# Attention and two MoE layers in one kernel: loads of the second pair and splits of w1 at another place in the order

## The edit

Four places are touched. The transfers of pair 1's values and of the first two pieces of w1 wait until pair 0's local values are done (semaphore s_pvl), and the load of pair 3's q and k stands behind one half of w3. In a pair on ScalarE the copies of the second and third group of transposes come first, then the cast of the fold, then the cast of the piece of w1. Before the loop ScalarE does the first pair's exponentials of the means after three more casts. On VectorE the maxima of pair 1 stand before the low part of the first fold, and the release of the banks of the values (s_olfree) before pair 1's normalization.

```diff
--- before.py
+++ after.py
@@ -392,9 +392,11 @@
             load_half(1, 0, 0)
             load_vw(0, 0)
             load_v4(0, 0)
-            next_qk(3, 1)
             sp.wait_ge(s_half, 2)
             load_half(1, 1, 1)
+            next_qk(3, 1)
+
+            sp.wait_ge(s_pvl, 1)
             load_vw(1, 1)
             load_v4(1, 1)
             load_w1(0, 0)
@@ -1147,21 +1149,21 @@
                     act.wait_ge(s_vm, PAIRS)
                     act.wait_ge(s_sl, PAIRS)
                     chunk_hi(0)
+                if ahead:
+                    copy_transposes(i + 1, (1, 2))
+                if fold and b == 1:
+                    fold_hi(n + 1, FOLD_BANK)
                 if piece:
                     piece_hi(i, b, n)
-                if fold and b == 1:
-                    fold_hi(n + 1, FOLD_BANK)
-                if ahead:
-                    copy_transposes(i + 1, (1, 2))
 
             w3_hi(0, 0)
             wo_hi(0)
             exp_local(0, 0)
             wo_hi(1)
-            exp_means(0, 0)
             wo_hi(2)
             wo_hi(3)
             w3_hi(1, 0)
+            exp_means(0, 0)
             for i in range(HK, KF):
                 wo_hi(i)
             fold_hi(0, 5)
@@ -1459,11 +1461,13 @@
                 wo_lo(i)
             norm_local(0, 0)
             norm_means(0, 0)
+            max_local(1, 1)
+            max_means(1)
             fold_lo(0, 5)
-            softmax(1, 1)
-            norm_means(1, 1)
             dve.wait_ge(s_foldfree, 1)
             nc.vector.sem_inc(s_olfree, 1)
+            norm_local(1, 1)
+            norm_means(1, 1)
             with dve.Fori(0, 2) as batch:
                 for hp in range(HP):
                     pair(batch * HP + hp, hp % 2, hp, batch)
```

## The program it belongs to

```python
# q, k, v: 4 x 8 x 576 x 64; x becomes 2304 x 512
q_d, k_d, v_d = means of 4 neighbouring rows                  # 144 rows
out_d = softmax(scale * q_d @ k_d.T) @ v_d
mask = abs(pos[:, None] - pos[None, :]) < 4
out_local = softmax(where(mask, scale * q @ k.T, -1e9)) @ v
x = repeat(out_d, 4) + out_local                              # heads side by side
x = ((x @ w1) * (x @ w2)) @ w3 @ w_out                        # d_ff 1024
for each of 8 experts:                                        # routed by argmax of x @ w_gate
    out[mask] = gate * (relu(x[mask] @ w1_e) @ w2_e)
```

## Baseline

| | |
|---|---|
| time, median of 3 runs | 698.15 us |
| the profiled execution: time, span | 697.72 us, 696.0 us |
| TensorE busy (matmul) | 672.0 us, 97% of the span |
| VectorE, ScalarE, GpSimd busy | 396.4, 266.4, 166.5 us |
| share of TensorE in the chain that ended last | 94% |

### Profiler output for the unedited kernel

The page is one execution under the profiler, slowest core; times in us unless marked ns, Lnnn a source line. Parts: engine busy times, 40 slices in busy tenths (PEclk is TensorE's granted clock), DMA queues, the critical chain, the costliest instruction groups (busy, mean ns, idle before and its releaser), DMA issues.

```text
span 696.0 us, 16104 instructions
## 1 busy us (share of the span) xinstructions
PE 672.0 (97%) x6029; PEld 609.0 (87%) x6030; DVE 396.4 (57%) x946; ACT 266.4 (38%) x596; POOL 166.5 (24%) x181
## 2 busy tenths in 40 slices
PE   6699999999999999999999999999999999999995
PEld 4588888899899899899899898887979999989894
DVE  7666776843147457367377288644728557356370
ACT  4455565642222213123122124325626655355340
POOL 3478876430000100100100302044030330312101
PEclk9799999999999999999999999999999999999998
DMA  8678977640310110200200440525556466375401
GB/s 285 185 194 237 249 223 199 148 127 0 122 47 1 28 17 0 34 11 0 45 0 0 126 186 16 153 59 191 168 174 238 154 224 238 105 252 178 136 27 39
DMA packets 45461, 83.82 MB, mean 120 GB/s; under 512 B 10858, under 2 KB 19052, under 8 KB 45296
## 3 DMA queue, kind: packets, MB, share of 16 engines
q1 hardware_dynamic: 40928, 72.26, 34.6%
q0 software_dynamic: 4496, 11.07, 5.0%
HBM read 73.83 MB, written 11.18 MB: 122 GB/s over the span
## 4 chain that ended last, share of the span: by engine, by line
PE 94%; DVE 2%; issue 1%; ACT 1%; DMA 1%; POOL 0%; SPq 0%; POOLq 0%; DVEq 0%
PE ps L820 29%; PE ps L939 16%; PE ps L931 15%; PE ps L862 14%; PE ps L702 6%; PE ps L765 3%; PE ps L727 2%; PE ps L748 2%; PE ps L777 2%; PE ps L717 2%; PE ps L744 1%; PE ps L921 1%; DVE w_s L1333 1%; PE ps L990 1%; DMA w_r<-in_w3t 1%
## 5 line engine op out<-in xcount | busy, mean ns | idle before, releaser
L820 PE MATMUL ps<-x_s,w_s 128*128 128x384 f32 x1152 | 201.8, 335 | 0.0
L820 PEld LDWEIGHTS ps<-x_s,w_s 128*128 128x128 f32 x1152 | 199.8, 188 | 0.6 <-issue 0.2
L939 PE MATMUL ps<-w_s,h_s 128*128 128x512 f32 x504 | 116.9, 391 | 0.9 <-DVE h_s L1333 0.9
L931 PE MATMUL ps<-x_s,w_s 128*128 128x256 f32 (+2 forms) x768 | 110.0, 303 | 3.0 <-issue 1.6
L931 PEld LDWEIGHTS ps<-x_s,w_s 128*128 128x128 f32 x768 | 108.4, 190 | 4.5 <-issue 3.3
L939 PEld LDWEIGHTS ps<-w_s,h_s 128*128 128x128 f32 x504 | 93.9, 188 | 20.3 <-DVE h_s L1333 1.1
L862 PE MATMUL ps<-w3o_s,h_s 128*128 128x512 f32 x432 | 101.0, 392 | 0.0
L862 PEld LDWEIGHTS ps<-w3o_s,h_s 128*128 128x128 f32 x432 | 80.4, 188 | 16.3
L1490 DVE CUSTOM_DVE_ANT_0 junk<-x_sb,wg 128x512 f32<-128x512 f32 x128 | 88.2, 689 | 4.1 <-DVE logits L1490 1.3
L1483 DVE TENSOR_TENSOR p_sb<-a_sb,ps 128x384 f32<-128x384 f32 x48 | 26.7, 555 | 110.1 <-ACT a_sb L1185 105.5
L1333 DVE TENSOR_TENSOR w_s<-e_raw,w_s 128x512 fp32r<-128x512 f32 (+1 forms) x96 | 81.1, 867 | 6.7 <-ACT w_s L1203 4.4
(11 more groups left out here) (149 smaller groups left out, 674.4 us busy)
## 6 DMA issues: line engine op xcount, KB each, us to landing
e_raw<-in_ew SPq DMA_DIRECT2D x16, 2048.0 KB, 8.4
qk_b<-in_qk SPq DMA_DIRECT2D x16, 582.0 KB, 5.8
v_b<-in_v SPq DMA_DIRECT2D x16, 288.0 KB
x_rows<-x_sb SPq DMA_DIRECT2D x18, 256.0 KB, 5.0
w_r<-in_w3t SPq DMA_DIRECT2D x16, 256.0 KB, 3.3
vw_b<-in_vwin SPq DMA_DIRECT2D x16, 240.0 KB, 4.0
vw_b<-in_vwin SPq DMA_DIRECT2D x16, 192.0 KB, 4.4
w_r<-in_wo SPq DMA_DIRECT2D x8, 256.0 KB, 7.0
```

Of the source, the lines that this page charges most:

```text
L820: mm = nc.tensor.matmul(ps[:, 2 * (f % 2) + w, 0:C], w_s[:, s, col:col + P], x_s[:, r, k, :], start=(k == 0 and n == 0), stop=(k == KD - 1 ...
L931: mm = nc.tensor.matmul(ps[:, f % 2, 0:width], w_s[:, s, k * FF + f * P:k * FF + (f + 1) * P], x_s[:, r, k, c0:c0 + width], start=(k == 0 ...
L939: mm = nc.tensor.matmul(ps[:, 4 + m, :], h_s[:, s, f, P * m:P * (m + 1)], w_s[:, r, col:col + D], start=(f == 0 and n == 0), stop=(f == KF ...
```

## Measured

New time over old: 1.0478, so slower.

The changed kernel takes 731.82 us (median of 4 runs, 730.58 to 733.17) beside 698.2 us for the kernel before: a ratio of 1.0478, 95% interval 1.0456 to 1.0500. It is 33.6 us slower; 16.1 us slower was forecast, and 731.82 lies outside the range given.

What follows compares the result with a forecast made beforehand. The prediction took TensorE, gapless in the attention pair loop, as the bound, with every wait landing on the end: 698.15 + 19.4 lost - 3.2 gained at the start = 714.3 us, range 709.5 to 719.5.

Steps and rivals of the forecast that it cites:

- the late cast of a piece of w1: Pair loop: ScalarE's cast behind the transpose copies starts TensorE's means of values at about 58.27 us, not 56.03.
- The size of a wait: TensorE's delay before a pair's means of values: 2.24 us, or 2.6 us in the four odd pairs with the fold's cast.
- the sum: Attention pair loop: waits in eight pairs, 4 x 2.24 + 4 x 2.6 = 19.4 us lost, each landing on the end.
- The gain at the start: Start of the kernel: 3.2 us gained, 2.5 us from TensorE's wait in pair 0 and 0.7 us from earlier splits.
- the gap of 4.22 us inside pair 0's local values: TensorE's unexplained wait in pair 0, taken for instructions loading behind the postponed transfers; 2.5 us given back.
- earlier casts: Start of the kernel: ScalarE's earlier splits of w_out bring perhaps 0.7 us.

## Looking back

### Why the prediction was right in its direction and wrong in its size

**The main cause: GpSimd's queue.** The forecast said that the late cast of a piece of w1 would delay the means of the next pair's values on GpSimd, and with them TensorE. That is shown. GpSimd works in the order of its program, and the low part of the piece stands ahead of those means. The new order on ScalarE alone, put into the kernel before, takes 733.79 us (ratio 1.0498, 1.0464 to 1.0533); the changed kernel with the old order back takes 697.12; and the changed kernel with the means ahead of the piece on GpSimd takes 695.94, though ScalarE keeps the changed order. The direction was right for the reason given.

**The size of a wait was right.** Forecast were 2.24 us in a pair without the fold's cast and 2.6 us in one with it; the trace of the changed kernel has 2.25 to 2.27 and 2.73 to 2.74. There are seven such waits, not the eight forecast, 17.7 us and not 19.4: in pair 1 a gap of 2.2 us, for which the profile shows no cause, took the wait's place. With ScalarE's order alone changed there are eight, 20.0 us together.

**The step that failed: the sum held only the waits.** The forecast let every microsecond that TensorE waits land on the end once. It took a turn (from one pair's means of values to the next) as the old one plus the wait, with every matmul at its old duration, and so put the cost of the clock at nothing. But behind each wait TensorE runs at the lower of its two clock levels: granted 0.50 from 125 to 129 us, and 0.77 and 0.79 over whole turns that had 1.00 before. The eight matmuls of the means of values take 1.23 us and not 0.71, and the half of the fold up to 5.16 us and not 3.0. A turn of 12.46 us is thus 7.58 of work, 2.25 of wait and 2.63 of clock. The Trainium skill, on the page "TensorE: Matmul & The Clock Gate" in its Part 1, says that the gate on this clock knows two states, half rate and full, and that activity releases the throttle; the 0.50 behind a wait and the 1.00 from 131.5 to 135 us agree.

That the missing half is the clock is shown by filling the wait. With 20 spare matmuls before the means of values of each pair in the loop the granted clock was 1.00 in the six turns from pair 2 to pair 8, and they took 61.1 us where the changed kernel takes 74.4, although the spare matmuls are themselves work. That is one run, but all six turns agree.

**The account.** From pair 1's to pair 8's means of values the changed kernel takes 124.74 - 38.05 = 86.7 us, with the old order put back 93.00 - 37.80 = 55.2: 31.5 us more, of which 17.7 are waits and the other 13.8 the lower clock (with the old order one of these turns, the first, ran in part at the lower clock too, so this is a difference). The next turn waits for nothing and still takes 10.45 us where it takes 7.59 with the old order: 2.9 more. Together 34.4 us, and the two medians differ by 34.7; the runs with the old order spread from 693.77 to 701.56 us, so that this fits so closely is partly luck. TensorE's busy time gives the same size without it: 688.9 us with the same instructions, 672.0 in the kernel before, 16.9 more. So the loss is about half waiting (17.7) and half clock (16.7).

**The gain at the start was too large a term.** Forecast were 3.2 us: 2.5 from the gap of 4.22 us inside pair 0's local values and 0.7 from earlier casts. All that the change does beside ScalarE's order in a pair, measured together by putting that order back, has a ratio of 0.9984 (0.9960 to 1.0009), so no gain is shown. The gap did shrink with the loads postponed, to 0.6 us in that run, and pair 0's means of values start 4.2 us earlier. But a gap of 2.4 us opened one pair later, and the lower clock behind it took more, until 1.3 us were left at pair 2. The forecast also named no cost of the later transfers: in that run the first piece of w1 lands at 33.23 us, and the work behind it on ScalarE and GpSimd lets pair 1's means of values start no sooner than 37.80 us, so at most 2.9 of the 4.2 us could have been kept even without the gap. Whether these gaps are the loading of instructions behind other transfers, as the forecast supposed, was not tried and stays open.

### What to carry to other kernels

Before an operation is put later on one engine, look at what stands behind its consumer in the next engine's queue: here pieces of w1 held up means that TensorE needed at once, though in the kernel before TensorE first used w1 at 136.7 us, some 45 us after the last piece was ready. In the kernel before, GpSimd ended these means 0.24 us ahead of TensorE's start on them; that was no slack, for the hand-over takes as long where TensorE does wait. If waits like these (2.25 to 2.74 us, one in each turn) fall on a TensorE that was busy throughout, price them with the matmuls behind them at the lower clock as well; here that doubled them. A late producer can also be made harmless by turning the consumer's queue round: with the means ahead of the piece the time was that of the kernel before, within the interval (ratio 0.9983, 0.9955 to 1.0012).

### What the runs showed that was not expected

Behind each of the seven waits of 2.25 to 2.74 us the granted clock was at its lower level, in a stage where TensorE was busy for 9.2 to 10.6 us of each turn of 11.5 to 13.4 us. With the wait cut to 0.36 us by the spare matmuls it stayed at 1.00.

The lower level outlasts the wait. From the means of values on, TensorE worked without a pause and still ran at 0.50 for 3.17 us behind one wait and for 6.26 us behind another (the changed kernel: window, its length, busy us and instructions of PE, PEld, DVE, ACT and POOL, the granted clock, the share of the DMA engines, GB/s):

```profile
62.83:66.00 3.17, 3.17 (x15) 2.58 (x16) 1.29 (x3) 1.15 (x3) 1.53 (x2) 0.50 0.69 240
124.74:131.00 6.26, 6.26 (x22) 4.96 (x23) 1.92 (x6) 1.41 (x4) 4.24 (x5) 0.50 0.17 61
```

And the length of a wait did not depend on the clock. Whether a half of the fold took 3.7 or 5.2 us (the shortest and the longest of these turns), the means of values started 5.8 us after its end, or 6.3 us where the fold's cast stands in front too: both TensorE's local values and GpSimd's series start from that end, so a slower fold moved both.
